# Linear attention and two mixers on one core: loads, a flag and weight splitting of the first batch reordered, U product in four quarters

### What does this kernel compute?

```python
# q, k, v, f_logit: (4, 8, 768, 48)
f = 1 / (1 + exp(-f_logit))
for t in range(768):                                   # per batch and head
    state = f[t][:, None] * state + outer(k[t], v[t])
    y[t] = q[t] @ state
x = y as (4, 768, 384)
# first mixer: U (768, 32), V (32, 768), w_ch1 (384, 1536), w_ch2 (1536, 384)
u = x + (x.T @ U @ V).T
x = u + relu(u @ w_ch1) @ w_ch2
# second mixer: w_theta (384, 384), w_tok_r and w_tok_i (768, 768), w_ch (384, 384)
theta = x @ w_theta
u = x + w_tok_r @ (x * cos(theta)) + w_tok_i @ (x * sin(theta))
out = u + relu(u @ w_ch)
```

### What does the change do?

The first batch loads f one chunk ahead of q, k and v, and all six chunks stand in the queue ahead of most of the gate, U, V and weight loads. The flag takes the decays of the first batch from its own scans (`ends`), and the gates of the batches 1 to 3 have a buffer each, with their exponentials and sums at the steps ("A", 4) to ("y", 5). U is loaded once and not three times; its product runs with 32 output rows on four column groups of TensorE (two halves of the tokens, two halves of the columns), and a second matmul with ones in `add_parts` adds the parts and repeats them three times. GpSimd makes w1h alone, VectorE makes w1l in place after the flag and between the LEAD steps, and GpSimd splits w_ch2 in 12 pieces after the attention of the first batch.

```diff
-ALONE = list(ATTENTION)
+ALONE = [("f", 0), ("G", 0), ("L", 0), ("f", 1), ("G", 1), ("K", 0), ("N", 0)]
...
-GATE_EXP = {("A", _a): _a for _a in range(B)}
-GATE_SUM = {("G", 2 + _a): _a for _a in range(B)}
+GATE_EXP = {("A", 4): [1], ("y", 4): [2, 3]}
+GATE_SUM = {("y", 4): [1], ("A", 5): [2], ("y", 5): [3]}
...
-LEAD_HI = {s: n for n, s in enumerate(s for s in R_INDEX if s[0] in ("h", "t"))}
+LEAD_HI = {s: n for n, s in enumerate(s for s in R_INDEX if s[0] == "t" or s == ("h", 1))}
...
# sync: loads of the first batch
+            load_f(0, 0)
+            for c in range(C - 1):
+                load_f(0, c + 1)
+                load_qkv(0, c)
+            load_gate(1)
+            load_qkv(0, C - 1)
+            load_gate(2)
             for n in range(3):
-                sp.dma_start(uw[:, :, n, :], U.rearrange("(c p) r -> p c r", p=P)).then_inc(s_uw, 16)
                 sp.dma_start(vw_raw[n * R:(n + 1) * R, :], V).then_inc(s_v3, 16)
-            for a in range(B):
-                if a > 0:
-                    sp.wait_ge(act_gate, a)
-                sp.dma_start(gate_raw[:, :, :], f_logit[a].rearrange("h (p t) d -> p h (t d)", p=RP)
-                             ).then_inc(s_gate, 16)
-                load_chunk(0, 2 + a)
-                if a < 3:
-                    ks = slice(a * KF // 3, (a + 1) * KF // 3)
-                    sp.dma_start(w1_raw[:, a, :], w_ch1[a * P:(a + 1) * P, :]).then_inc(s_w1[a], 16)
-                    sp.dma_start(w2_raw[:, ks, :], w_ch2.rearrange("(k p) n -> p k n", p=P)[:, ks, :]
-                                 ).then_inc(s_w2[a], 16)
+            sp.dma_start(uw[:, :, :], U.rearrange("(c p) r -> p c r", p=P)).then_inc(s_uw, 16)
+            load_gate(3)
+            for n in range(3):
+                sp.dma_start(w1_raw[:, n, :], w_ch1[n * P:(n + 1) * P, :]).then_inc(s_w1[n], 16)
+            for n in range(3):
+                ks = slice(n * KF // 3, (n + 1) * KF // 3)
+                sp.dma_start(w2_raw[:, ks, :], w_ch2.rearrange("(k p) n -> p k n", p=P)[:, ks, :]
+                             ).then_inc(s_w2[n], 16)
...
# gpsimd
             for n in range(3):
-                (w_ch1 and w_ch2 by thirds: high = tensor_copy, low = subtract)
+                pool.wait_ge(s_w1[n], 16)
+                pool.tensor_copy(w1h[:, n, :], w1_raw[:, n, :]).then_inc(pool_w1h, 1)
...
             first(0)
+            for n in range(3):
+                pool.wait_ge(s_w2[n], 16)
+                for k in range(n * KF // 3, (n + 1) * KF // 3):
+                    pool.tensor_copy(w2h[:, k, :], w2_raw[:, k, :]).then_inc(pool_wh, 1)
+                    pool.wait_ge(pool_wh, k + 1)
+                    pool.tensor_tensor(w2l[:, k, :], w2_raw[:, k, :], w2h[:, k, :].bitcast(FP32), ALU.subtract
+                                       ).then_inc(pool_w, 1)
...
# vector
+                    if isinstance(a, int):
+                        dve.tensor_copy(ends[:, c, :], decay[:, c % 2, :, P - 1]).then_inc(dve_ends, 1)
...
+                if step == ("h", 0):
+                    ins = dve.tensor_copy(h_part[:, :], got[:, 0:HALF])
...
             dve.tensor_scalar(general[:, :], most_row[:, :], SAFE_DECAY, None, ALU.is_gt).then_inc(dve_flag, 1)
+            w1_low(0)
+            w1_low(1)
...
             for step in LEAD:
                 lead(0, step)
+                if step == ("h", 0):
+                    w1_low(2)
...
# tensor
                 if step[0] == "h":
                     if i == 0:
                         pe.wait_ge(x_ready, a + 1)
-                    for c in range(C):
-                        ins = pe.matmul(to[0:R3, 0:HALF], uw[:, c, :, :].rearrange("p n r -> p (n r)"),
-                                        x_tile[:, c, i * HALF:(i + 1) * HALF], start=(c == 0), stop=(c == C - 1))
+                        for n3 in range(C // 2):
+                            for part in range(4):
+                                c, half = (C // 2) * (part % 2) + n3, part // 2
+                                ins = pe.matmul(to[R * part:R * part + R, 0:HALF], uw[:, c, :],
+                                                x_tile[:, c, half * HALF:(half + 1) * HALF], start=(n3 == 0),
+                                                stop=(n3 == C // 2 - 1), tile_position=(0, R * part))
+                    else:
+                        pe.wait_ge(dve_r, NR * a + R_INDEX[("h", 0)] + 1)
+                        for half in range(2):
+                            ins = pe.matmul(to[0:R3, half * HALF:(half + 1) * HALF],
+                                            add_parts[:, half, :, :].rearrange("p n r -> p (n r)"), h_part[:, :],
+                                            start=True, stop=True)
...
+                    if j == 0 and i == 0:
+                        pe.wait_ge(pool_w, per * (third + 1))
...
-            pe.wait_ge(pool_w, 6)
+            pe.wait_ge(dve_w1, 3)
             with pe.Fori(0, B - 1) as b:
```

More of the change, by code:

```diff
@@ L1 @@
+import math
 import concourse.bass as bass
@@ L36 @@
 SAFE_DECAY = 40.0
+SAFE_SCALE = SAFE_DECAY / math.exp(SAFE_DECAY)
 ATTENTION = [("f", 0), ("G", 0), ("f", 1), ("G", 1), ("L", 0), ("K", 0), ("N", 0)]
-ALONE = list(ATTENTION)
+ALONE = [("f", 0), ("G", 0), ("L", 0), ("f", 1), ("G", 1), ("K", 0), ("N", 0)]
 for _c in range(C):
@@ L215, in program @@
         in_head = sb("in_head", [P, 2])
-        most = sb("most", [C, B])
+        most = sb("most", [C, B - 1])
         most1 = sb("most1", [C, 1])
+        ends = sb("ends", [P, C, NP])
+        end_most = sb("end_most", [P, 1])
         most_row = sb("most_row", [1, 1])
@@ L224, in program @@
             w1h = sb("w1h", [P, KD, FF], F32R, one)
+            with ExitStack() as raw:
+                w1_raw = sb("w1_raw", [P, KD, FF], FP32, raw)
             w1l = sb("w1l", [P, KD, FF], F32R, one)
             w2h = sb("w2h", [P, KF, DM], F32R, one)
+            with ExitStack() as raw:
+                w2_raw = sb("w2_raw", [P, KF, DM], FP32, raw)
             w2l = sb("w2l", [P, KF, DM], F32R, one)
@@ L242, in program @@
             u_tile = sb("u_tile", [P, C, DM], FP32, one)
-            uw = sb("uw", [P, C, 3, R], FP32, one)
+            uw = sb("uw", [P, C, R], FP32, one)
+            h_part = sb("h_part", [P, HALF], FP32, one)
+            add_parts = sb("add_parts", [P, 2, 3, R], FP32, one)
             vw = sb("vw", [R3, S], F32R, one)
@@ L256, in program @@
             with ExitStack() as raw:
[L257 to L260, removed]
+                gate_raw = [sb(f"gate_raw{n}", [RP, H, RT * D], FP32, raw) for n in range(1, B)]
+                gate_exp = [sb(f"gate_exp{n}", [RP, H, RT * D], BF16, raw) for n in range(1, B)]
             with ExitStack() as gen:
@@ L320, in program @@
         s_pads = sem("pads_cleared")
+        s_parts = sem("add_parts_made")
         s_uw, s_v3, act_v3, dve_v3 = sem("u_loaded"), sem("v_thrice_loaded"), sem("act_v_hi"), sem("dve_v_lo")
@@ L323, in program @@
         s_w2 = [sem(f"w2_loaded{n}") for n in range(3)]
-        pool_wh, pool_w = sem("pool_weights_hi"), sem("pool_weights_lo")
+        pool_wh, pool_w = sem("pool_w2_hi"), sem("pool_w2_lo")
+        pool_w1h, dve_w1 = sem("pool_w1_hi"), sem("dve_w1_lo")
         pe_r, pe_kb, pe_y, pe_s, pe_m = (sem(n) for n in (
@@ L333, in program @@
         s_x2 = [sem(f"x2_stored{n}") for n in range(NXS)]
-        s_gate, act_gate, pe_sum, dve_most, pe_most = (sem(n) for n in (
-            "gate_loaded", "act_gate_bf16", "pe_decay_sums", "dve_most", "pe_most_transposed"))
-        dve_flag = sem("dve_general_flag")
+        s_gate = [sem(f"gate_loaded{n}") for n in range(1, B)]
+        act_gate, pe_sum, dve_most, pe_most = (sem(n) for n in (
+            "act_gate_bf16", "pe_decay_sums", "dve_most", "pe_most_transposed"))
+        dve_ends, dve_flag = sem("dve_decay_ends"), sem("dve_general_flag")
         g_loaded, g_pads, g_pe_t, g_act_t, g_dve_f = (sem(n) for n in (
@@ L365, in _, with load, load_f, load_qkv @@
         def _(sp):
-            def load_chunk(a, c):
+            def load(a, c, src, dst, loaded):
                 rows = slice(c * P, (c + 1) * P)
-                used = not (isinstance(a, int) and a == 0 and c < 2)
-                if used:
-                    sp.wait_ge(pe_r, r_done(a, "f", c - 2))
[L371 to L377, removed]
+                sp.dma_start(dst[:, c % 2, :, 0:D],
+                             src[bass.ds(a, 1), :, rows, :].rearrange("a h s d -> s (a h) d")
+                             ).then_inc(loaded[c % 2], 16)
+            def load_f(a, c):
+                if not (isinstance(a, int) and a == 0 and c < 2):
+                    sp.wait_ge(pe_r, r_done(a, "f", c - 2))
+                load(a, c, f_logit, f_in, s_f)
+            def load_qkv(a, c):
+                if not (isinstance(a, int) and a == 0 and c < 2):
+                    sp.wait_ge(pe_r, r_done(a, "k", c - 2))
+                load(a, c, q, q_in, s_qk)
+                load(a, c, k, k_in, s_qk)
```

(82 more changed lines are left out.)

11 lines of the change are left out of this document (removed).

### Where does the old version spend its time?

The page is one execution under the profiler, slowest core; times in us unless marked ns, Lnnn a source line. Parts: engine busy times, 40 slices in busy tenths (PEclk is TensorE's granted clock), DMA queues, the critical chain, the costliest instruction groups (busy, mean ns, idle before and its releaser), DMA issues.

```text
span 781.0 us, 14751 instructions
## 1 busy us (share of the span) xinstructions
PE 728.9 (93%) x5625; PEld 695.1 (89%) x5625; DVE 400.2 (51%) x767; ACT 290.0 (37%) x469; POOL 125.8 (16%) x99
## 2 busy tenths in 40 slices
PE   3567699999999999999999999997999999999998
PEld 2335599999999999999999999996999999999998
DVE  3578456474256564265664341365446356346315
ACT  5555145443044452064361130336233223333311
POOL 1554000000000000000000000006443442341430
PEclk9868989999999999999999999999999999999999
DMA  9996405241005341014400063003003202202101
GB/s 166 219 260 113 81 14 91 52 92 33 21 22 92 63 81 32 24 38 73 81 12 2 31 224 140 1 21 126 28 11 112 61 10 88 73 20 67 55 1 60
DMA packets 123734, 54.48 MB, mean 70 GB/s; under 512 B 104000, under 2 KB 121664, under 8 KB 123680
## 3 DMA queue, kind: packets, MB, share of 16 engines
q1 hardware_dynamic: 120224, 48.97, 28.6%
q10 hardware_dynamic: 3456, 4.72, 1.8%
HBM read 44.24 MB, written 9.44 MB: 69 GB/s over the span
## 4 chain that ended last, share of the span: by engine, by line
PE 84%; DMA 6%; DVE 3%; ACT 3%; issue 2%; SPq 1%; POOLq 0%; DVEq 0%; ACTq 0%
PE bank L978 22%; PE bank L980 21%; PE bank L979 21%; DMA gate_raw<-in_f_logit_dram 6%; PE bank L1022 3%; PE bank L1046 2%; PE bank L1005 2%; PE bank L1143 2%; PE bank L1068 2%; PE bank L1040 2%; ACT gate_exp L672 1%; PE bank L1077 1%; PE bank L1055 1%; PE bank L1015 1%; PE bank L996 1%
## 5 line engine op out<-in xcount | busy, mean ns | idle before, releaser
L548 POOL TENSOR_TENSOR zf<-xa,sincos 128x384 f32<-128x384 f32 x48 | 49.3, 1048 | 570.3 <-PE bank L980 461.4
L978 PE MATMUL bank<-uth,w1h 128*128 128x384 f32 x288 | 101.7, 353 | 2.6 <-DVE utl L810 1.2
L978 PE MATMUL bank<-w2h,hh 128*128 128x384 f32 x288 | 101.4, 352 | 0.0
L978 PE MATMUL bank<-zh,wth 128*128 128x384 f32 x288 | 99.7, 346 | 0.0
L980 PE MATMUL bank<-uth,w1l 128*128 128x384 f32 x288 | 97.6, 339 | 0.0
L979 PE MATMUL bank<-utl,w1h 128*128 128x384 f32 x288 | 97.4, 338 | 0.0
L980 PE MATMUL bank<-zh,wtl 128*128 128x384 f32 x288 | 96.9, 336 | 0.0
L979 PE MATMUL bank<-zl,wth 128*128 128x384 f32 x288 | 96.7, 336 | 0.0
L980 PE MATMUL bank<-w2h,hl 128*128 128x384 f32 x288 | 96.6, 335 | 0.0
L979 PE MATMUL bank<-w2l,hh 128*128 128x384 f32 x288 | 96.4, 335 | 0.0
L619 ACT ACTIVATE hh<-bank 128x384 fp32r<-128x384 f32 x96 | 46.9, 488 | 128.7 <-PE bank L980 128.6
(11 more groups left out here) (119 smaller groups left out, 1315.3 us busy)
## 6 DMA issues: line engine op xcount, KB each, us to landing
f_in<-in_f_logit_dram SPq DMA_DIRECT2D x24, 192.0 KB, 4.2
q_in<-in_q_dram SPq DMA_DIRECT2D x24, 192.0 KB, 3.2
k_in<-in_k_dram SPq DMA_DIRECT2D x24, 192.0 KB, 3.9
v_in<-in_v_dram SPq DMA_DIRECT2D x24, 192.0 KB, 4.3
gate_raw<-in_f_logit_dram SPq DMA_DIRECT2D x4, 1152.0 KB, 11.3
w_raw<-in_moe_w_ch_dram SPq DMA_DIRECT2D x6, 768.0 KB, 6.7
x_spill<-x_out ACTq DMA_DIRECT2D x24, 192.0 KB, 2.0
xa<-x_spill SPq DMA_DIRECT2D x24, 192.0 KB, 3.1
```

The lines of the kernel that those rows point to most:

```text
L548: ins = pool.tensor_tensor(zf[:, k % 2, i, :], xa[:, k % C, :], sincos[k % 2][:, i, :], ALU.mult)
L978: pe.matmul(out_ap, wh, xh, start=start, stop=False)
```

### How long did it take before?

| | |
|---|---|
| time, median of 3 runs | 786.05 us (783.94 to 786.39) |
| profiled execution, its own time | 782.62 us |
| its span | 781.0 us |
| PE busy | 728.9 us (93%) |
| DVE busy | 400.2 us (51%) |
| ACT busy | 290.0 us (37%) |
| POOL busy | 125.8 us (16%) |
| PE share of the chain that ended last | 84% |
| DMA share of the same chain, nearly all `gate_raw` | 6% |
| DMA queue q1 | 120224 packets, 48.97 MB |

### What did the forecast say?

It took the opening to be bound by a chain of gate loads, 14 to 15 us to gain there, and 6.5 us from the U product in three later batches: 786 - 15 - 6.5 = 764.5 us, 8 in 10 between 757 and 773.

### Faster or slower?

Change in run time: -3.1%.

The kernel after takes 760.82 us (median of 4 runs, 759.84 to 761.22) against 785.64 us of the kernel before (median of 4): ratio 0.9691, 95% interval 0.9664 to 0.9718, some 24 us less. The prediction was 764.5 us with a range of 757 to 773 us. In the profiled executions the span fell from 781.0 to 758.2 us, by 22.8 us; the mixer's first product moved from 97.88 to 80.64 us, which is 17.2 us, and what follows shrank from 683.1 to 677.6 us, by 5.6 us.

What follows compares the result with a forecast made beforehand.

Steps and rivals of the forecast that it cites:

- 2.2 us gained for each of the three later batches: U product on four column groups: from 4.1 us to about 1.2 plus 0.65 for adding matmuls; 6.5 us in all.
- 1.2 forecast: U product of each batch: four column groups overlapping should bring its 4.1 us to about 1.2 us.
- 0.65 forecast: Cost in us of the adding matmuls that follow the U product in four column groups.
- about 60 us, 19 us gained: First batch's attention: first N ends near 13.5 us, five more by about 60 us and not 79.3.
- The term of 9.3 us per chunk: First batch's attention: pace without gate waits, taken from one chunk of 9.8 us with a gate sum inside.
- The term of 5 us: Opening behind the attention: two more gate sums, with w1l on DVE, give back some 5 us.
- the two further gate sums: Opening, behind the last attention steps: two more gate sums than before, at 2.7 us each.
- the pace of VectorE and ScalarE: First batch's attention: with chunk loads ahead of the gates, DVE and ACT set its pace, 9.3 us per chunk.
- the chain of gate loads: Opening: four gate loads, each held back by the previous exponential and followed by an f load, from 13.0 to 65.5 us.
- The way to slower: Opening: chunk 5 delays gates and weights, attention stays at 12 us per chunk, mixer near 105 us: 787 to 789; slower 0.03.

### Why was the prediction right, and where its steps were off?

The prediction was 764.5 us (757 to 773); the kernel took 760.82 us. Main cause: the attention of the first batch no longer shares its time with the gate loads, exponentials and sums of the other batches nor with GpSimd's splitting of the weights, so that one chunk takes 7.84 us and not 12.6 us, and the last "N" of that attention ends at 53.19 us and not at 79.30. With the gates of the batches 1 to 3 left out of the kernel before and GpSimd's splitting moved behind the attention it ended at 60.52 us: these two account for 18.8 of the 26.1 us. Of the other 7.3 us, 2.2 lie ahead of the first "N" and 4.7 in one chunk that waits for the gate load of batch 0, which the kernel after does not make; that part was read from the chains and not tested alone. The earlier end of the attention moved the first product of the mixer from 97.88 to 80.64 us. The second cause is the U product in four column groups, which gave 5.6 us over the three later batches. 17.2 + 5.6 = 22.8 us is the whole difference of the profiled spans.

**The U product was right in mechanism and, by the profiles, in size.** The prediction took 2.2 us gained for each of the three later batches, 6.5 us in all. With the U product alone put back, the kernel took 768.04 us, and the part behind the opening had again the 683.1 us of the kernel before, against 677.6 us. With it alone added to the kernel before, that part took 676.9 us. So 1.9 to 2.1 us per batch. The twelve matmuls took 1.18 us at full clock (1.2 forecast) and the adding ones 0.86 us (0.65 forecast). By the times of all runs the U product is worth somewhat more, 7.2 us taken back (768.04 against 760.82) and 8.9 us alone; the profiled executions are single ones, and that of the kernel before lies 1.9 us below the median of its runs, so the size is known to some 2 us only.

**The size of the opening's gain was nearly right, by two errors that cancel.** The prediction had the sixth "N" end at about 60 us, 19 us gained, and 5 us given back behind it. Measured: 53.19 us, 26.1 us gained, and 8.9 us given back (from the sixth "N" to the mixer 27.4 us, before 18.6 us). The term of 9.3 us per chunk was too large: it was read from a chunk of the kernel before that lasted 9.8 us with a gate sum of 2.7 us on TensorE at its head, and only 0.5 us was taken off for that. The term of 5 us was too small, though it took the two further gate sums at 2.7 us each and they took 1.46 us each. It left out the wait for the third gate load, which landed at 60.29 us behind the queue: from the last "N" to the flag it took 13.1 us, before 6.8, and 6.9 with the gates left out of the new kernel. And it put w1l at nothing, since the two sums alone make 5.4 us: VectorE's first two subtractions took 4.92 us beside GpSimd. From the flag to the mixer it took 14.3 us, before 11.8, in spite of the shorter U product; there the granted clock was 0.50 from 67.9 us on, where the kernel before had 1.00 in its U product and 0.86 behind it.

**The pace was put to the wrong engines.** With the loads out of the way the attention was to run at the pace of VectorE and ScalarE. In the kernel after the chain of waits from 14 to 41 us is about 61% TensorE, the rest nearly all VectorE, and ScalarE is not on it.

**The cause named for the opening was half of it.** The prediction took the chain of gate loads for the limit. With the gates of the batches 1 to 3 left out of the kernel before, the attention (its last copy into x_tile) ended at 87.9 us, against 86.2 us with nothing changed. With GpSimd's split moved behind the attention it ended at 88.2 us. With both it ended at 67.4 us. The kernel before had two limits of nearly the same length lying over each other. The chain of waits names the one that ended last at each step and is silent on the other. The timeline of the kernel before had shown the other: from 62 to 69 us, beside the end of the splitting, two state products took 2.07 us and not 0.72, and a product of the "N" step (`excess`) 2.62 us and not 0.69. The change takes both away, so that the prediction came out, and this is luck in part: for the gates alone the same reasoning would have promised most of the 19 us, and leaving them out brought none.

**The way to slower did not open.** It feared that chunk 5 would hold the gates and weights back in the in-order queue at 12 us per chunk. The queue did hold them back: the DMA engines were busy for 0.57 and 0.79 of 20 to 30 and 30 to 40 us, and the last gate landed late. But the chunks took 7.84 us, so this cost only part of the gain. With the gates left out of the new kernel altogether it took 753.13 us and the mixer started at 73.55 us: so about 7.1 us is the most that a better placing of the gates could be expected to give in the opening.

**What was still to be had.** With the gate loads moved into the idle DMA time and with transposes of no use to anyone that kept TensorE busy between the steps, the kernel took 754.27 us, ratio to before 0.9628, against 0.9698 for the kernel after. The transposes alone gave 4.0 us, the moved loads alone 2.1 us, which is within the intervals. Making w1l on GpSimd alone gave nothing (760.00 against 760.37 us): the mixer started 2.8 us sooner, of which w1l explains 1.2, and 1.3 to 1.7 us were lost again while the longer splitting slowed the next batch's scans from 1.37 to 3.11 us.

### What carries over to other kernels?

Before taking the chain of waits for the limit, look at whether the same instruction takes several times its usual time in the same stretch: two limits can lie over each other, and moving one alone can bring nothing. When a pace is read from a stretch in order to forecast it without something, take out of it also what that something costs inside the stretch. Where TensorE waits in short gaps ahead of a long run of matmuls, idle transposes into a free bank are worth a try: here they delayed nothing that could be measured, the granted clock was 1.00 and not 0.50, and the time fell by 4.0 us.

### What did the runs show of the hardware?

- A VectorE instruction with both inputs in SBUF beside one of GpSimd waits until GpSimd's is over: four scans 8.88 us and not 1.37, a product 3.79 us and not 0.69; products with one input in PSUM kept 0.66 to 0.69 us. A tensor_scalar with its only input in SBUF was slowed too, to 3.63 us and not 0.43.
- Twelve fp32 matmuls of 32 output rows on four column groups took 1.18 us, where twelve of 96 rows took 4.1 us, both of 192 columns and at a granted clock of 1.00.
- The granted clock in 70 to 80 us was 0.50 with TensorE busy for 5.41 us of it and 5.28 us of the ten before, and 1.00 with 8.04 and 8.07 us.
